# Experts by falling number of slots, and the wait for a slot's scatter moved behind the next gather

**Trace summary.** The page is one execution under the profiler, slowest core; times in us unless marked ns, Lnnn a source line. Parts: engine busy times, 40 slices in busy tenths (PEclk is TensorE's granted clock), DMA queues, the critical chain, the costliest instruction groups (busy, mean ns, idle before and its releaser), DMA issues.

```text
span 667.9 us, 14758 instructions
## 1 busy us (share of the span) xinstructions
PE 643.3 (96%) x4246; PEld 527.3 (79%) x4247; DVE 448.9 (67%) x1057; ACT 325.4 (49%) x700; POOL 218.4 (33%) x305
## 2 busy tenths in 40 slices
PE   6999999999999999999999988999999989999995
PEld 5888888888788888887888776678888867888884
DVE  6889898988638989889999876372222277273221
ACT  4767767777434445444444473262122266263211
POOL 4666566666311222212234263211111111111111
PEclk9999999999999999999999999999999999999999
DMA  6233434432030100100105152552311188241111
GB/s 198 84 104 105 132 93 118 127 87 73 2 158 32 59 36 31 63 31 35 62 32 171 35 115 61 174 175 90 115 47 47 37 266 269 79 157 32 47 32 41
DMA packets 33576, 61.02 MB, mean 91 GB/s; under 512 B 9713, under 2 KB 10865, under 8 KB 33410
## 3 DMA queue, kind: packets, MB, share of 16 engines
q1 hardware_dynamic: 29458, 49.77, 24.0%
q0 software_dynamic: 3936, 10.51, 4.7%
q10 hardware_dynamic: 144, 0.29, 0.2%
HBM read 47.24 MB, written 13.84 MB: 91 GB/s over the span
## 4 chain that ended last, share of the span: by engine, by line
PE 85%; DVE 5%; issue 3%; ACT 3%; DMA 2%; SPq 0%; ACTq 0%; DVEq 0%; POOL 0%; POOLq 0%
PE H L1436 15%; PE OE L1596 14%; PE HE L1596 14%; PE OUT L1493 12%; PE ring L1395 8%; PE O L1410 7%; PE S L1384 6%; PE HTP L1590 2%; PE TR L1513 2%; PE S L1377 2%; DMA raw<-in_w 1%; PE XTP L1574 1%; ACT wx L724 1%; DVE wx L1246 1%; DVE scr L943 1%
## 5 line engine op out<-in xcount | busy, mean ns | idle before, releaser
L1596 PE MATMUL OE<-wx,t_hi 128*128 (+1 forms) x320 | 103.5, 405 | 2.6 <-DVE t_lo L1267 1.5
L516 POOL TENSOR_SCALAR prob<-prob,rinv 128x512 f32<-128x512 f32 (+2 forms) x144 | 84.2, 602 | 56.9 <-DVE rinv L870 56.9
L1596 PE MATMUL HE<-wx,x_hi 128*128 (+1 forms) x320 | 102.2, 401 | 0.4 <-DVE x_lo L1262 0.3
L1003 DVE SCALAR_TENSOR_TENSOR dot<-x,emb_b 128x512 bf16<-128x512 f32 x120 | 90.7, 791 | 0.0
L1493 PE MATMUL OUT<-wx,t_hi 128*128 128x512 f32 x288 | 89.6, 392 | 1.0 <-DVE t_lo L993 1.0
L631 ACT ACTIVATE prob<-S,nmax 128x512 f32<-128x512 f32 (+2 forms) x144 | 77.7, 561 | 24.0 <-DVE nmax L862 24.0
L1436 PE MATMUL H<-wx,x_hi 128*128 128x512 f32 x288 | 81.4, 404 | 0.4 <-ACT embT L744 0.3
L862 DVE TENSOR_REDUCE nmax<-S 128x1 f32<-128x512 f32 (+2 forms) x144 | 65.6, 510 | 10.2 <-PE S L1387 9.6
L773 ACT ACTIVATE scr<-HE 128x512 f32<-128x512 f32 x40 | 23.9, 596 | 98.4 <-PE HE L1596 97.6
L1596 PEld LDWEIGHTS HE<-wx,x_hi 128*128 128x128 f32 x320 | 59.0, 190 | 12.5 <-issue 0.7
L1267 DVE TENSOR_TENSOR t_lo<-HTP,t_hi 128x512 fp32r<-128x512 f32 x40 | 27.6, 691 | 61.2 <-ACT t_hi L778 61.2
(11 more groups left out here) (200 smaller groups left out, 1180.1 us busy)
## 6 DMA issues: line engine op xcount, KB each, us to landing
raw<-in_w SPq DMA_DIRECT2D x40, 512.0 KB, 4.5
x_rows<-x SPq DMA_DIRECT2D x18, 256.0 KB, 2.3
k_raw<-in_kT SPq DMA_DIRECT2D x15, 288.0 KB, 3.2
vm<-in_v_main SPq DMA_DIRECT2D x16, 256.0 KB, 2.6
wraw<-in_w_moe SPq DMA_DIRECT2D x16, 256.0 KB, 3.4
x_rows_ahead<-x SPq DMA_DIRECT2D x14, 256.0 KB, 2.1
q_raw<-in_qT SPq DMA_DIRECT2D x16, 144.0 KB, 3.0
q_raw<-in_qT SPq DMA_DIRECT2D x16, 128.0 KB, 2.7
```

Source lines behind the costliest of these rows:

```text
L516: nc.gpsimd.tensor_scalar(p, p, rinv[:, r:r + 1], 1.0, ALU.mult, ALU.mult).then_inc(norm_done, 1)
L1003: last = nc.vector.scalar_tensor_tensor(dot[:, e, :], x2[:, u, :], 1.0, emb_b[:, e, :], ALU.mult, ALU.mult, accum_out=logits[:, bass.ds(t, ...
L1596: mm = T.matmul(to, x[:, k, :], wx[:, bass.ds(par, 1), part, chunk, :].rearrange("p o n -> p (o n)"), start=(first and n == 0), stop=(last ...
```

**Old kernel.**

| | before |
|---|---|
| median of three runs | 674.11 us (672.15 to 674.72) |
| profiled execution, time | 669.64 us |
| profiled execution, span | 667.9 us |
| granted TensorE clock, mean | 0.993 |
| PE busy | 643.3 us, 96% |
| DVE busy | 448.9 us, 67% |
| ACT busy | 325.4 us, 49% |
| POOL busy | 218.4 us, 33% |
| chain that ended last: PE, DVE, issue, ACT, DMA | 85%, 5%, 3%, 3%, 2% |

**Task.**

```python
x = attention(q, k, v)                       # 2304 tokens x 512
h = x @ w_in                                 # 512 -> 1024
solu = h * softmax(h)
x = layer_norm(solu, g_ln) @ w_out           # 1024 -> 512

logits = unit(x) @ unit(expert_emb).T / tau  # 8 experts
idx = argmax(logits); gate = softmax(logits)[idx]
for e in range(8):
    mask = idx == e
    out[mask] = gate[mask, None] * (relu(x[mask] @ w1[e]) @ w2[e])
```

**Modification.** Two things. The star keeps its place, by a term that outweighs any number of slots; the experts behind it are ordered by falling number of slots, equal ones as before. Since that number is known only in `slots_of`, the comparison of the experts moves there, with a step that makes its key, and `TABLES`, the count of steps after which the tables hold, grows by two. And `rows_out` no longer waits for its own scatter: that wait and the count on `y_free` are `rows_free`, which in the loop runs for the slot before, behind this slot's gather. For slot 0 it stays behind the scatter.

```diff
-ONEHOT, ..., TABLES = ..., 100
+ONEHOT, ..., TABLES = ..., 102
...
                 pool.indirect_dma_start(out_d, bass.IndirectOffsetOnAxis(ap=rows, axis=0), yrow, None,
                                         bounds_check=N - 1, oob_is_err=False).then_inc(sc_done, 16)
+
+            def rows_free(s):
                 wait_reg(pool, sc_done, s * 16 + 16)
                 pool.sem_inc(y_free, 1)
...
             rows_out(0, ahead_rows(0))
+            rows_free(0)
...
             def one_slot(s):
                 gather(s + 2)
+                rows_free(s - 1)
+                pool.drain()
                 rows_out(s, idx[:, 1:2])
-                pool.drain()
...
                 begin(V.scalar_tensor_tensor(end, ranks, float(E), rel, ALU.mult, ALU.add))
                 yield
                 settle()
-                begin(V.tensor_tensor(before[:, 0], over_mid(end, E), over_last(end, E), ALU.is_lt))
+                begin(V.scalar_tensor_tensor(end, least, -float(E), end, ALU.mult, ALU.add))
                 yield
...
                 step(V.tensor_copy(n_sl, tmp_i[:, 1, :]))
+                step(V.scalar_tensor_tensor(rel, n_sl, -float(2 * E), end, ALU.mult, ALU.add))
+                step(V.tensor_tensor(before[:, 0], over_mid(rel, E), over_last(rel, E), ALU.is_lt))
                 step(V.tensor_tensor(before[:, 1], before[:, 0], over_mid(n_sl, E), ALU.mult))
```

More of the change, by code:

```diff
@@ L59 @@
 RECORDS = P + E * REGION
-ONEHOT, DEST, SHIFTED, GATED, STAR, LOGITS, TABLES = (5, 34, 55), (11, 40, 64), (14, 43, 58), (17, 47, 67), 22, (44, 49), 100
+ONEHOT, DEST, SHIFTED, GATED, STAR, LOGITS, TABLES = (5, 34, 55), (11, 40, 64), (14, 43, 58), (17, 47, 67), 22, (44, 49), 102
 SPLITS = WCH // 2
```

**Estimate beforehand.** TensorE was taken to set the expert stage's pace. The order was given 3.5 us plus about 0.4 to 1 us, some 4.2 us, the wait nothing: 674.1 - 4.2 = 669.9 us, range 668.0 to 671.8.

**After the run.** The kernel now needs 0.76% less time.

| | before | after |
|---|---|---|
| median of 11 runs each | 674.11 us (671.66 to 675.96) | 669.01 us (666.04 to 672.45) |
| ratio, 95% interval | | 0.9924 (0.9902 to 0.9946) |
| profiled execution, span | 667.9 us | 665.6 us |
| scatter of slot 9 to scatter of slot 19 | 129.84 us | 127.39 us |
| last scatter's issue to the end of the span | 5.55 us | 3.13 us |

The kernel became 0.76% faster, 5.1 us by the medians. The two profiled executions lie only 2.3 us apart in span, because the one of before was lucky: its time of 669.64 us is 4.5 us under its own median, that of after (667.38 us) only 1.6 us. The last three rows of the table say where. The kernel gains in the stretch behind slot 9 (2.45 us) and at the end (2.42 us), and the profiled run after loses 2.62 us in the first slots of the expert stage.

A forecast was written before the change was run, and what follows sets the result against it.

The forecast's parts named there:

- slot 11's excess over slot 10: Expert stage: slot 11 took 16.71 us against slot 10's 13.20 us; the 3.5 us excess goes with falling order.
- The transfer of 4.85 us: Weight transfer, only just issued, that ScalarE was said to stand behind in slot 11 before its first ReLU at 549.72 us.
- about 0.4 to 1 us of lateness around it: Lateness around slot 11, claimed to go besides its 3.5 us excess, some 4.2 us in all.
- frees an engine that was not late: I give it nothing: GpSimd's wait moved behind the next gather: GpSimd sat waiting for VectorE's index, not the scatter before; gain nothing.
- two more small steps of VectorE: Ahead of the tables: two added VectorE steps, about 0.45 us (an estimate), fit into its 0.49 us idle for ScalarE.
- rows freed behind the gather hold VectorE back in every slot: Strongest way to slower: 0.4 us in each of 18 slots, less 4.2 us, about 677.5 us; slower by over 0.5% 0.03.
- the pace read from eight slots: Expert stage, scatter of slot 11 to that of slot 19: 99.93 us for eight slots, about 12.4 us each.

**Why the prediction was right, and in which parts it was wrong.**

The forecast was 669.9 us, 4.2 us faster; measured were 669.01 us and 5.1 us. The mechanism that the forecast rested on, the stall of one slot, was right. That the sum came out near was luck: the order of the experts was given 4.2 us and the place of GpSimd's wait nothing, and the traces show about 2.9 us for the order and 1.9 us for the wait. The two errors cancel.

The main cause has two halves. A slot is 128 rows of one expert, and its time is that from the scatter ahead of it to its own; slots 10 to 19, behind those of the expert that comes first in both kernels, the star, are the ones whose order changed. An undisturbed one takes 12.4 us. A splitting slot is the first of an expert behind the star that isn't the last: in it, ScalarE splits the next expert's weights into high and low parts, in program order with the slot's own work.

The first half is the stall of slot 11, which took 16.71 us before and 12.69 us after. Where an expert has a single slot, the next slot splits too, and ScalarE stands behind a weight transfer just requested (before the change one issued at 543.98 us, which took 4.3 us and held ScalarE for 2.2 us) before it can do that slot's first ReLU. With the experts by rising number of slots, so that three splitting slots follow each other, two slots in a row took 16.67 and 16.56 us; with the order of before and the new wait it was one of 16.50 us; by falling number none. So slot 11 gains 4.0 us, and slot 12 0.3 us, but 1.9 us of that come back: 0.8 us in slot 18, which now splits, 0.5 us in slot 19 behind it, and 0.55 us in the slot behind the middle splitting slot (12.62 us, where it was 12.07 us). In all the ten slots became 2.45 us shorter. The order also made the last scatter land 0.5 us sooner behind its issue (2.5 us, where it was 3.0 us), as the last slot now has few rows.

The second half is the end of the span: before, it came 2.55 us behind the landing of the last scatter, after, 0.6 us. With the order changed alone it was 2.5 us, with the wait moved alone 0.6 us. GpSimd's wait for a slot's own scatter had kept the tests of the two unused slots and the end of the loop (665.9 to 667.1 us) behind the last landing; with the wait in the next slot, which the last slot doesn't have, they run while the scatter is under way (662.3 to 663.6 us).

The steps, one by one:

- That slot 11's excess over slot 10, "3.5 us, goes" when the one-slot expert comes last, because two splitting slots no longer follow each other: right. The kernel has two one-slot experts, and neither stalls anything: one follows a splitting slot by three, and the last has nothing to split. The transfer of 4.85 us that the forecast named is not the one that ScalarE stood behind but the next.
- That "about 0.4 to 1 us of lateness around it" goes too, for some 4.2 us by the order in all: the mis-sized term. In the ten slots 3.5 us went and 1.1 us of lateness came, which leaves 2.45 us. The slots behind the three splitting slots took 12.69, 12.62 and 12.86 us after, 1.0 us together over undisturbed ones, because their first ReLU waits for the last split of the slot before, however many slots follow. Before, the slots behind slots 11 and 14 took 12.74 and 12.07 us, nothing over in sum. The 12.07 us may have been luck of the one execution: with the old order and the moved wait, the same slot took 12.72 us and the ten slots 130.40 us, against which the order gives 3.0 us and not 2.4.
- That moving GpSimd's wait behind the next gather "frees an engine that was not late: I give it nothing": wrong at one place, the last slot. Within the slots it was worth nothing: where the forecast looked, the gather waited 5.77 us before and 5.76 us after for VectorE's index, and with the wait moved alone the ten slots took no less than before. Before, in slot 12, GpSimd was late: the scatter ahead took 6.4 us to land, and the gather was issued 7.97 us behind that scatter, where it is 6.12 us with the wait moved alone; but the slot took 12.74 us, and 12.80 us with the wait moved. In the last slot nothing follows to hide behind, and there the wait had put 1.2 us of loop tests, with the steps around them about 2 us, behind the last transfer. The chain of waits ended with the last scatter's instruction and did not show the 5.55 us behind it; the span's end, set beside the last scatter's issue and its landing, did.
- That two more small steps of VectorE, about 0.45 us, fit into 0.49 us of its idle time: right. They took 0.46 us, and the operand that VectorE makes next started at 415.25 us against 415.23 us.
- That "rows freed behind the gather hold VectorE back in every slot", 0.4 us each, as the strongest way to a slower kernel: it did not happen. Undisturbed slots take 12.4 us before and after. Its sum is also off: 0.4 us in 18 slots less 4.2 us gives 677.1 us, not 677.5 us. So is the pace read from eight slots, 99.93 us, which is 12.5 us each and not 12.4 us, since one of them splits; neither bears on the forecast.

By the traces the order makes 2.4 us in the slots and 0.5 us in the last landing, and the wait's place 1.9 us behind that landing, 4.8 us together; the medians say 5.1 us, with an interval from 3.6 to 6.6 us. That the quicker landing is the order's and not the wait's shows in the changes taken one at a time: 2.5 us with the order changed alone, 3.1 us with the wait moved alone. Timed one at a time, the order gave 0.48% (0.2 to 0.75), or 3.2 us, and the wait 0.15% (-0.03 to 0.32). That the wait's part is 1.9 us rests on the ends of the traces; its time alone came out at 1.0 us, with an interval that holds both 1.9 us and nothing.

**What to carry to other kernels.**

When work for the next stage is done in program order ahead of a stage's own, two such stages in a row are the case to look for: order the pieces so that the short ones come where nothing is left to prepare. A wait that costs nothing in the middle of a loop, because its engine is early there, is to be looked at once more in the last turn: what the engine still has to do behind it, loop tests included, lies behind the last transfer. And one profiled execution is not the median: set its time beside the median before two traces are subtracted, and compare stretch by stretch.

**What was not expected of the hardware.**

The tests of a loop cost more than their records. GpSimd's compare-and-branch records last 40 to 58 ns each, but the three tests, with each unused slot's own test (L338, 50 and 55 ns) and the register steps between them, take from 665.9 to 667.1 us, about 0.6 us for each unused slot. The Trainium skill, Advanced Engine Details and Errata, section "Control Flow Timing", gives about 108 ns for a compare-and-branch; GpSimd's records here are shorter, and a whole turn of an unused slot takes several times as long.

The gather of slot 2, issued while weights are being loaded, takes another time in every run. The rows of the chain of waits, first before, then with the order alone, with TensorE's transpose behind it in both:

```profile
423.33 4.87 DMA scr<-x_rows,idx
428.25 0.66 PE XTP L1574 x4
```

```profile
425.53 6.94 DMA scr<-x_rows,idx
432.52 1.12 PE XTP L1576 x4
```

It took 5.57 us after the change, 6.10 us with the wait alone, 6.78 us with the drain moved and 6.02 us with the order turned round. TensorE stands still for it, 1.0 us before and 3.1 us with the order alone, and behind the longer stand its granted clock was lower for a while. That isn't so of every longer stand: with the wait alone it stood 2.5 us, and the clock stayed at 1.00 in every window up to 456 us. Windows of 8 us in that stretch (us, busy PE, PEclk, DMA share, GB/s), before and with the order alone; 1.00 is the upper of its two levels, 2.4 GHz, and 0.79 a mean over time at both, 2.4 and 1.2 GHz:

```profile
432.00:440.00 8.00, 7.69 (x41) 1.00 0.56 172
```

```profile
432.00:440.00 8.00, 7.48 (x28) 0.79 0.37 124
```

The scatters of slots 0 and 9 lay 114.96 us apart with the gather of 4.87 us and 119.77 us apart with that of 6.94 us. In the other four traces the gathers of 5.57, 6.02, 6.10 and 6.78 us went with 117.58, 117.80, 117.12 and 118.62 us. That fits the profiled run before being so far under its median, with the shortest gather of the six, and it is of the size of the spread of the runs (666 to 672 us after the change); with one trace of each kernel it is not shown to be the cause. What lengthens the gather was not tried; the kernel with the wait alone, which has no added steps of VectorE, has a long one too, so those steps are not needed for it.
